# First 128 tokens of the delta rule: a second product in other banks, a first level shared by two engines, and 28 unread products

**Profiler page.** One profiled execution on the slowest core, in us unless ns is written; L12 is line 12 of the kernel. 1 busy time (PEld: TensorE's weight loads), 2 busy tenths in 40 slices (PEclk: granted clock), 3 DMA queues, 4 the chain that ended last, 5 costly groups with the idle time before them and its releaser, 6 DMA issues. The chain is left out here.

```text
span 1637.3 us, 37649 instructions
## 1 busy us (share of the span) xinstructions
PE 1571.7 (96%) x15674; PEld 1399.5 (85%) x15674; DVE 826.6 (50%) x1473; ACT 525.3 (32%) x1008; POOL 347.5 (21%) x503
## 2 busy tenths in 40 slices
PE   4898999999989989999999999999899999999999
PEld 3787888888878979999999999999788888888887
DVE  5777888788533335555555555555542222222222
ACT  3334344444321332233322343232342222222222
POOL 4654554555314620003200131000000000000000
PEclk9899999999999999999999999999999999999999
DMA  5335443452257463032331241220120000000000
GB/s 131 75 88 131 103 121 94 112 126 75 80 198 270 161 225 116 1 116 81 113 116 52 65 136 62 84 78 1 48 98 20 1 20 0 20 0 19 0 20 20
DMA packets 183902, 134.05 MB, mean 82 GB/s; under 512 B 84384, under 2 KB 153376, under 8 KB 183744
## 3 DMA queue, kind: packets, MB, share of 16 engines
q1 hardware_dynamic: 183744, 131.78, 27.0%
HBM read 106.59 MB, written 25.17 MB: 80 GB/s over the span
## 5 line engine op out<-in xcount | busy, mean ns | idle before, releaser
L1400 DVE SCALAR_TENSOR_TENSOR acc<-ebank,pn,acc 128x384 f32<-128x384 f32 x312 | 189.0, 611 | 81.7 <-PE ebank L1485 81.7
L1484 PE MATMUL ebank<-w2sh,hpool 128*128 128x384 f32 x576 | 194.6, 338 | 0.0
L1485 PE MATMUL ebank<-w2sh,hpool 128*128 128x384 f32 x576 | 193.7, 336 | 0.0
L1483 PE MATMUL ebank<-w2sl,hpool 128*128 128x384 f32 x576 | 192.4, 334 | 0.0
L1441 DVE SCALAR_TENSOR_TENSOR hpool<-ebank,hpool 128x512 fp32r<-128x512 f32 x144 | 99.7, 692 | 156.6 <-ACT hpool L1354 156.6
L1354 ACT ACTIVATE hpool<-ebank 128x512 fp32r<-128x512 f32 x144 | 86.2, 599 | 240.3 <-PE ebank L1485 240.2
L1741 DVE TENSOR_TENSOR prod<-gbank,gate 128x512 f32<-128x512 f32 x72 | 49.7, 690 | 208.2 <-ACT gate L1688 208.2
L1483 PE MATMUL ebank<-xpool,wch 128*128 128x512 f32 x296 | 116.6, 394 | 6.3 <-DMA xpool<-x_lo 5.9
L1485 PE MATMUL ebank<-xpool,wch 128*128 128x512 f32 x296 | 118.5, 400 | 0.0
L1484 PE MATMUL ebank<-xpool,wcl 128*128 128x512 f32 x296 | 118.0, 399 | 0.0
L1484 PEld LDWEIGHTS ebank<-w2sh,hpool 128*128 128x128 f32 x576 | 108.0, 187 | 11.6
(11 more groups left out here) (209 smaller groups left out, 3637.6 us busy)
## 6 DMA issues: line engine op xcount, KB each, us to landing
xpool<-x_hi SPq DMA_DIRECT2D x34, 256.0 KB, 3.1
xpool<-x_lo SPq DMA_DIRECT2D x34, 256.0 KB, 4.1
xpool<-xc_hi SPq DMA_DIRECT2D x26, 256.0 KB, 5.4
xpool<-xc_lo SPq DMA_DIRECT2D x26, 256.0 KB, 5.9
brep<-in_beta SPq DMA_DIRECT2D x24, 256.0 KB, 5.6
k_raw<-in_k SPq DMA_DIRECT2D x12, 384.0 KB, 4.1
v_raw<-in_v SPq DMA_DIRECT2D x12, 384.0 KB, 6.1
q<-in_q SPq DMA_DIRECT2D x12, 384.0 KB, 6.1
```

Source lines behind the costliest of these rows:

```text
L1400: return nc.vector.scalar_tensor_tensor(out=rows, in0=src[:, 0:D], scalar=pn[:, tile, e:e + 1], in1=rows, op0=ALU.mult, op1=ALU.add)
L1483: mm(dst, stat[0], mov[1], start=first, stop=False, skip_group_check=True)
L1484: mm(dst, stat[1], mov[0], start=False, stop=False, skip_group_check=True)
L1485: return mm(dst, stat[0], mov[0], start=False, stop=last, skip_group_check=True)
```

**Timings so far.**

| | us |
|---|---|
| Median of 3 runs | 1635.75 (1633.92 to 1638.5) |
| The profiled execution | 1639.75, its span 1637.3 |
| PE busy | 1571.7 (96%) |
| DVE, ACT, POOL busy | 826.6, 525.3, 347.5 |

**Reference program.**

```python
for t in range(S):                       # B=4, H=8, S=768, D=48
    kt, vt, bt = (k_n[:, :, t], v[:, :, t], beta[:, :, t, None])
    y[:, :, t] = np.einsum('bhd,bhde->bhe', q[:, :, t], state)
    v_old = np.einsum('bhde,bhd->bhe', state, kt)
    state = state + bt[:, :, :, None] * np.einsum('bhd,bhe->bhde', kt, vt - v_old)
...
for e in range(E):                       # experts: x 3072x384, E=4, F=1024
    h = np.maximum(x @ w1[e], 0.0)
    out += p[:, e:e + 1] * (h @ w2[e])
...
gate = 1.0 / (1.0 + np.exp(-(x @ w_gate)))   # 384 to 1536 and back
val = x @ w_val
return (gate * val @ w_out).astype(np.float32)
```

**Modification.** The second half's key product of the first window is written to `ebank` (banks 4 and 7) and no longer waits for the masks of the first half. VectorE writes two of the four diagonal pieces of `XY[1]` in that window, counted by a new semaphore, and GpSimd the other two. TensorE gets products of the identity with itself into bank 6: 10 after the transposes of beta, 4 after the second turn of the keys, and 14 after the second key product.

```diff
--- before.py
+++ after.py
@@ -86,6 +86,7 @@
 
         c32 = sb("c32", [P, max(b for _, b in pl32.values())])
         c16 = sb("c16", [P, max(b for _, b in pl16.values())], F16)
+        free = ebank
         mask = c32[:, slice(*pl32["mask"])].unsqueeze(1).to_broadcast([P, 4, P])
         eye = c16[:, slice(*pl16["eye"])]
         small_eye = c16[:, slice(*pl16["small_eye"])]
@@ -171,6 +172,7 @@
         qk_done = sem("qk_done")
         ah_done = sem("ah_done")
         x1_done = sem("x1_done")
+        x1_share = sem("x1_share")
         lv_rdy = sem("lv_rdy")
         xy_done = sem("xy_done")
         yt_done = sem("yt_done")
@@ -528,7 +530,7 @@
                         past(pool, x1_done, 2 * w + which)
                         pool.wait_ge(ku_done, 2 * (w + 1))
                         pool.wait_ge(ku_zeroed, 1)
-                        for b in range(NB):
+                        for b in range(2 if w == 0 and which == 1 else 0, NB):
                             mask = level_mask[quarter(b), 0:BLK].unsqueeze(1).to_broadcast([BLK, HH, BLK])
                             last = nc.gpsimd.tensor_tensor(XY[which][quarter(b), :, 0, :],
                                                            Ah[p][quarter(b), half(which), quarter(b)], mask, ALU.mult)
@@ -719,6 +721,14 @@
                         nc.vector.tensor_tensor(KQ[p][:, four(which), 0, :], wide(bank[which]),
                                                 brep[p][:, four(which), :], ALU.mult).then_inc(kb_done, 1)
                     if step == "first":
+                        if w == 0 and which == 0:
+                            dve.wait_ge(ah_done, 2)
+                            for b in range(2):
+                                share = level_mask[quarter(b), 0:BLK].unsqueeze(1).to_broadcast([BLK, HH, BLK])
+                                nc.vector.tensor_tensor(XY[1][quarter(b), :, 0, :], Ah[p][quarter(b), half(1), quarter(b)],
+                                                        share, ALU.mult).then_inc(x1_share, 1)
+                        if w == 0 and which == 1:
+                            dve.wait_ge(x1_share, 2)
                         dve.wait_ge(x1_done, 2 * w + which + 1)
                         nc.vector.transpose(Yn[which][:, :, :], XY[which][:, :, 0, :]).then_inc(yn_done, 1)
                     if step == "product":
@@ -727,7 +737,8 @@
                         dve.wait_ge(ap_rdy, 2 * w + which + 1)
                         past(dve, au_rdy, 2 * (w - 1))
                         for par in range(2):
-                            nc.vector.tensor_tensor(A32[p][:, every(which, par), :], wide(bank[par]), mask,
+                            src = free[par] if w == 0 and which == 1 else bank[par]
+                            nc.vector.tensor_tensor(A32[p][:, every(which, par), :], wide(src), mask,
                                                     ALU.mult).then_inc(ap_done, 1)
                         dve.wait_ge(ap_done, 4 * w + 2 * which + 2)
                         past(dve, my_rdy, 4 * (w - 1))
@@ -767,6 +778,12 @@
                     last = nc.tensor.transpose(bank[0][:, B * H * c:B * H * (c + 1)], brow[:, P * c:P * (c + 1)],
                                                ident[0:B * H, 0:B * H])
                 last.then_inc(b_rows, 1)
+                def busy(n):
+
+                    for _ in range(n):
+                        mm(bank[6][:, 0:P], ident[:, :], ident[:, :], start=True, stop=True)
+
+                busy(10)
                 pe.wait_ge(b_cols, 1)
                 pe.wait_ge(s_zeroed, 1)
 
@@ -905,12 +922,12 @@
                             last = nc.tensor.transpose(wide(bank[f])[:, i, :], src[:, 2 * pr:2 * pr + 2, :], ident[:, :])
                         return last
 
-                    def product(hf, kind):
+                    def product(hf, kind, to=bank):
 
                         for i in range(4):
                             for par in range(2):
                                 rows = slice(DP * par, DP * par + DP)
-                                last = mm(wide(bank[par])[:, i, :], kT[p][rows, 4 * hf + i, :],
+                                last = mm(wide(to[par])[:, i, :], kT[p][rows, 4 * hf + i, :],
                                           KQ[p][rows, 4 * hf + i, kind, :], start=True, stop=True)
                         return last
 
@@ -920,13 +937,17 @@
                             pe.wait_ge(ku_zeroed, 1)
                         past(pe, tq_done, 2 * (w - 1) + which + 1)
                         turn(which, kn64[w % 3]).then_inc(tr_rdy, 1)
+                        if w == 0 and which == 1:
+                            busy(4)
                     if step == "product":
                         if which == 0:
                             pe.wait_ge(kb_done, 2 * (w + 1))
                             pe.wait_ge(kt_done, 2 * (w + 1))
-                        else:
+                        elif w:
                             pe.wait_ge(ap_done, 4 * w + 2)
-                        product(which, 0).then_inc(ap_rdy, 1)
+                        product(which, 0, free if w == 0 and which == 1 else bank).then_inc(ap_rdy, 1)
+                        if w == 0 and which == 1:
+                            busy(14)
                     if step == "turn_q":
                         pe.wait_ge(q_in[p], 8 * (w - p) + 16)
                         pe.wait_ge(ap_done, 4 * (w + 1))
```

**After the run.** Run time stayed within half a per cent, down by 0.49%.

The changed kernel takes 1628.81 us (median of 9 runs, 1624.49 to 1635.23), the kernel before 1638.46 us (9 runs, 1630.81 to 1639.34). The ratio is 0.9951, with an interval of 0.9934 to 0.9969: about 8 us less (the medians stand 9.7 us apart), where 4.5 were forecast. The profiled execution took 1629.76 us, its span is 1627.8 us.

What follows compares the result with a forecast made beforehand. It took the first 30 us as bound by a chain across engines, not the matmul engine's work. Chain edits 2.3, clock 1.2 and fillers 0.8 sum to 4.3 us, plus a few tenths: 1631.2 us, range 1626.8 to 1636.0.

Steps and rivals of the forecast that it cites:

- What the chain ends earlier should reach the end nearly whole: First 30 us, before the first slot: time saved there carries nearly whole to the end, since the later order is unchanged.
- Other banks: Second key product at 18.31 us: in other banks it follows the first at once, and the mask comes 0.95 us earlier.
- Sharing: First level, second half: with two of four pieces on VectorE, GpSimd's part halves, 1.4 us less.
- The raised clock: Matmul engine, slow until about 32 us: if the first ten extra products raise its clock, first product and turns save 1.2 us.
- The fillers: Two filler sets ahead of the next levels save up to 1.6 us at the raised clock; half counted, 0.8 us.
- The few tenths for a first slot free of the low clock: Start of the first slot: it no longer falls at the low clock, which saves a few tenths of a us.
- The other side: Clock stays low, fourteen products take over 4 us and delay the first level product; 2.3 us gain given back, 1637 us.

Runs made afterwards that it cites:

- Wide products, banks, shared level: The changed kernel with its 28 extra products issued as 8 wide ones of up to 512 columns, 16 matmul instructions instead of 56: 1630.85 us, ratio 0.9956.

**Why the prediction came out near, and for the wrong reason.**

**The main cause.** The time fell because 56 matmul instructions, with as many weight loads, were added ahead of the rest of the matmul engine's program; the gain needs neither what they compute nor the clock that they keep up. With 28 small products of 32x32 alone, which leave the first key product at 2.08 us and the second first-level transpose at 26.55 us (26.46 before), the kernel took 1630.30 us, ratio 0.9952 (0.9929 to 0.9974); the whole change gives 0.9951 (0.9934 to 0.9969). With 46 small products, 92 instructions, it took 1640.06 us, ratio 1.0006 (0.9986 to 1.0027). In order of the added instructions, with the lead over the kernel before at the second product of the first level (26.96 us before):

| Kernel | Matmul instructions added | Lead, us | Ratio |
|---|---|---|---|
| Banks and shared level, no extra products | 0 | 1.7 | 0.9997 |
| Old, normalizing moved to the first slot | 0 | 0.0 | 1.0002 |
| Wide products, banks, shared level | 16 | 3.2 | 0.9956 |
| The change | 56 | 3.3 | 0.9951 |
| The change, normalizing moved to the first slot | 56 | 2.1 | 0.9956 |
| The change without sharing | 56 | 2.0 | 0.9959 |
| Extra products alone | 56 | 1.8 | 0.9965 |
| 28 small products alone | 56 | -0.1 | 0.9952 |
| The change, 28 products ahead of the first turn | 92 | 0.8 | 1.0011 |
| 46 small products alone | 92 | 0.1 | 1.0006 |

The ratio follows the second column, though not as more or less: five kernels with 56 lie at 0.9951 to 0.9965, four with 0 or 92 at 0.9997 to 1.0011. Within a number the lead changes nothing that these intervals can show. Two rows are less clean. The kernel with 16 added has the full gain and the lead too, and no run parts them. And the one with 28 products ahead of the first turn has, in its profiled execution, a VectorE operation held for 6.94 us that costs the matmul engine a wait of 4.91 us; that 92 instructions undo the gain rests on the kernel with 46 small products, which has no such wait.

**How the number acts** is in part shown. The matmul engine has waits for which the profile shows no engine and no transfer that ends them, up to 4.7 us long. Counting its matmuls, weight loads and sequencer rows from the start of the trace, 84 of the 95 such waits of 0.3 us or more, over eleven kernels, stand 192 or 193 beyond a multiple of 256; the number added decides which instruction falls there. (The other 11, one in each kernel near 460 us, are at one fixed instruction.) Before, one of 4.65 us stood in the middle of an expert product at 144.44 us; in the change and in the kernel with 28 small products one stood in another group, with eleven of its products left, at 137.72 and 142.13 us, and was 3.39 and 0.99 us long. Between the 2500th and the 2800th matmul of the old program (135.8 and 152.0 us before), around these waits, the kernel with 28 small products raised its lead from 1.1 to 5.4 us, and at the end it led by 5.3. The kernel with 46 had 5.1 us there too and lost it later, 2.6 us from 326 to 368 us (in the old kernel's times), where it has a wait of 1.56 us at such a place, and 3.9 us from 411 to 472 us, around waits of 1.02 and 4.09 us, the second at the fixed instruction. The sums from 30 to 500 us are 13.8 us before, 10.3 with the change, 9.9 with the 28 small products and 13.1 with the 46. But that is one profiled execution of each, and the length at one place differs between them: the kernel without extra products has 9.9 us, in an execution that took 1631.58 us where its median is 1635.6, the one with wide products has 11.6 at 1629.59 us, and the one with 28 products ahead of the first turn has 9.0 at 1637.90 us, with the wait of 4.91 us for VectorE besides. So that these waits carry all of the 8 us stays argued. The instruction queue of the kernel before moved 1.95 MB in 119 packets, 16 KB each. The Trainium skill ("Runtime: NRT & Kernel Launch", Instruction fetch mechanics) states that an engine's program is refilled in blocks of 16 KiB, which are 256 instructions, and that crossing a block is mostly hidden. The packet size and the places 256 rows apart agree, and most places have no wait of 0.3 us; the 4.65 us are not hidden. That a late refill is what ends these waits is inferred from that, and no run shows it.

**"What the chain ends earlier should reach the end nearly whole"** is the step that failed. The two edits of the chain without the extra products led by 1.7 us at 25 us and took 1635.6 us, ratio 0.9997 (0.9972 to 1.0023), and a kernel with no lead at 27 us had the full gain. A lead of 1.7 us is 0.1% and lies within the interval, so it may be worth its size; the 0.49% is not made of it. The forecast of 1631.2 us was 2.4 us off and in its range, but by luck: its terms, all of the first slots and the chain before them, are not what was measured at the end, and added instructions as such had no term.

**The terms themselves**, in the first 30 us:

- Other banks were to bring the second mask 0.95 us, and with it the transpose. Without the extra products the mask came 1.1 us earlier by them (19.20 instead of 20.51 us, less 0.2 for an earlier arrival of the keys). With the extra products in both, it came at 17.57 us with the other banks and at 17.79 without, and the transpose at 24.50 and 24.64 us: 0.1 us gained. GpSimd's first four pieces had grown from 2.81 to 3.7 us and became what the chain waits for. That growth was not foreseen, and this term was too large by 0.8 us.
- Sharing was to bring 1.4 us and brought 1.3 (24.50 to 23.20 us). VectorE's two pieces took 1.35 us in its idle time.
- The raised clock was to bring 1.2 us to turns and product. The first mask starts at 15.18 instead of 16.97 us; 0.2 us of that is an earlier arrival of the keys, so it brought about 1.6 us.
- The fillers were to bring 0.8 us: one set fell from 1.89 to 1.16 us, 0.73 us.

Together the lead was 4.0 us at the second level (31.89 to 27.91 us), near the 4.3 forecast because a term too large met one too small, and the rest of the 8 us is not from the start. The few tenths for a first slot free of the low clock can't be seen: the clock was not 0.50 at 40 to 42 us any more, but 0.77 and 0.80 from 42 to 50 us.

**The other side**, a clock that stays low and fourteen products that take over 4 us, did not come: they took 3.39 us, ended ahead of the first level product, and both halves' key products took 2.06 us together where one had taken 2.08. Its 1637 us were not worked out either: a gain of 2.3 us given back leaves the old time, 1635.75.

**The rival of the hold.** One of VectorE's operations beside GpSimd's long subtractions was held, for 3.1 us in the kernels before and after, but with those operations moved away the old kernel kept its time (ratio 1.0002) and the changed one its distance (0.9956). The holds of 6.7 and 6.9 us, in the kernel with the extra products alone and in the one with 28 products ahead of the first turn, each cost the matmul engine a wait of 4.7 to 4.9 us. Whether every run of these two has it, and how much of the second's lost gain it is, stays open.

**What to carry to other kernels.**

Before a gain of half a per cent is put down to an edit, add the same number of instructions without its effect, and a different number: here 28 meaningless small products gave 8 us and 46 gave nothing. Look at the waits marked "issue" of the busiest engine, and at whether they stand at even distances when its instructions are counted; if so, the number of instructions ahead of it is a knob of its own, and every ablation that changes it is confounded. And where a fast engine is brought forward, look again at its neighbour: as the second mask came to start beside GpSimd's first pieces, these took 0.9 us longer.

**What the runs showed of the hardware.**

- Waits of the matmul engine at fixed instructions: with the same number of instructions added, the same one waits (the one with eleven of its group left in all five kernels with 56 added), while its length differs, 4.65, 1.56 and 0.97 us at one place in the three kernels with none added. The places stand 256 rows of the engine apart (84 of 95 waits of 0.3 us or more); one more wait, of 2.2 to 4.1 us near 460 us, stays at its instruction in all eleven kernels.
- Two long waits were followed by a lower clock. The windows view of the kernel before around its wait of 4.65 us (busy PE and others, clock third from the end):

```profile
140.00:144.00 4.00, 0.00 (x0) 0.00 (x0) 1.62 (x7) 0.00 (x0) 1.61 (x2) 0.78 0.35 125
144.00:148.00 4.00, 3.56 (x87) 3.16 (x87) 1.95 (x5) 1.15 (x3) 0.00 (x0) 0.50 0.02 6
```

  Idle from 139.8 to 144.4 us, it then has 0.50 of its clock, the lower level of 1.2 GHz, for the next 4 us. In the changed kernel the engine was idle from 134.3 to 137.7 us, and has 0.54 and 0.61 from 136 to 140 and from 140 to 144 us. In the kernel with 28 small products, with two waits of about 1 us instead, the same windows show 1.00.
- The clock record reads 1.00 in the first 20 us of the kernel before, while the durations (2.08 us for products that take 1.16 us later) are those of a slower clock: at the start, durations tell more than the record.
- GpSimd's and VectorE's hold: a VectorE operation of 128x24 took 6.94 us, and one of 128x96 took 3.11 us in the kernel before and 6.68 with the extra products alone, beside subtractions of 3.5 us on GpSimd; in the first slot they took 0.18 and 0.49 us. The Trainium skill ("SBUF — State Buffer", Who interferes with whom) states that the two engines share a port pair under an exclusive lock, and that where VectorE's instruction is in one of its two-port modes, whoever issues first has the pair for its whole instruction while the other fully blocks. The trace agrees in that the held operation ends with a subtraction (80.12 and 80.08 us), though here with the second of two in a row.
